# A routed expert layer on one core: tiles of 384 and 448 rows in place of 384 and 256

### What is the reference?

```python
n_tokens, d_model, E, F = 3072, 384, 8, 1024
h = np.maximum(np.maximum(x @ w1, x @ w2), x @ w3)        # dense layer, on the attention's output
x = h @ w_out
noisy_logits = x @ w_gate + np.log1p(np.exp(x @ w_noise)) * noise
top2 = np.argpartition(-noisy_logits, 2, axis=1)[:, :2]    # two experts for each of 3072 tokens
...                                                        # softmax of the two logits: top2_w
for e in range(E):
    for k in range(2):
        mask = top2[:, k] == e
        h = np.maximum(x[mask] @ w1[e], 0.0)               # 384 -> 1024
        out[mask] += top2_w[mask, k, None] * (h @ w2[e])   # 1024 -> 384
```

### What does the change do?

A tile has 384 or 448 rows (`TW`). The plan counts in units of 64 rows: the number of tiles is the units over 7, rounded up, and as many tiles as there are units beyond 6 a tile are wide. The last 64 rows of a wide tile are a group of their own with its own bank, gather, earlier results, eviction and scatter. Gathers, turning, splitting of hidden and turned rows, eviction and scatter of the half group are made for every tile; its second product is made in wide tiles only. The pieces of the next expert's weights are loaded into expert 0's three buffers and one further buffer of the same size, in place of one buffer of four pieces.

```diff
+TW = T + 64
+PARTS = TS + 1
+UNIT = 64
-RESULT = (4, 5, 7)
+RESULT = (5, 7, 6)
+HALF_RESULT = 4
...
-        xgh = sb("xgh", [P, KD, T], F32R, where=turn1)
+        xgh = sb("xgh", [P, KD, TW], F32R, where=turn1)
...
-        ew_raw = sb("ew_raw", [P, W1P + W2P], where=turn2)
+        parts = e0_raw + [sb("ew_raw", [P, PIECE], where=turn2)]
...
# GpSimd: one more gather of x, of earlier results, and one more scatter per tile
+                pool.indirect_dma_start(xg_half[:, :], None, x_rows, bass.IndirectOffsetOnAxis(ent[0:UNIT, TS, 0:1], 0),
+                                        bounds_check=FAR, oob_is_err=False).then_inc(xg_in, 16)
...
+                pool.memset(prev_half[:, :], 0.0).then_inc(prev_clear, 1)
...
# VectorE: the plan, then the splits and the eviction
-                own(dve.tensor_scalar(halves, halves, P - 1, None, ALU.add))
+                own(dve.tensor_scalar(units, units, UNIT - 1, None, ALU.add))
...
-                own(dve.scalar_tensor_tensor(packed, tiles, TS, halves, ALU.mult, ALU.subtract))
-                own.settle()
-                own(dve.tensor_tensor(packed, packed, tiles, ALU.min))
+                own(dve.scalar_tensor_tensor(packed, tiles, -(T // UNIT), units, ALU.mult, ALU.add))
+                own.settle()
+                own(dve.tensor_scalar(packed, packed, 0, None, ALU.max))
...
-                dve.scalar_tensor_tensor(gl[:, f, :], ps[f % 4][:, 0:T], 0.0, gh[:, f, :].bitcast(F32), ALU.max, ALU.subtract
+                dve.scalar_tensor_tensor(gl[:, f, :], ps[f % 4][:, 0:TW], 0.0, gh[:, f, :].bitcast(F32), ALU.max, ALU.subtract
...
+                        dve.scalar_tensor_tensor(yrow_half[:, :], ps[HALF_RESULT][0:UNIT, 0:DM],
+                                                 ent2[0:UNIT, TS, 3:4].bitcast(F32), prev_half[:, :], ALU.mult, ALU.add).then_inc(row_ok, 1)
...
# TensorE
                         mm = pe.transpose(ps[TURN[k]][:, s * P:(s + 1) * P], xg[:, s, k * P:(k + 1) * P], ident[:, :])
+                        if s == 0:
+                            pe.transpose(ps[TURN[k]][:, T:TW], xg_half[:, k * P:(k + 1) * P], ident[0:UNIT, 0:UNIT])
...
+            def half_product(par, f):
+                return three_pass(ps[HALF_RESULT][0:UNIT, 0:DM], gh[:, f, T:TW], gl[:, f, T:TW], w2h[par][:, f * DM:(f + 1) * DM],
                                   w2l[par][:, f * DM:(f + 1) * DM], f == 0, f == F2T - 1)
...
-            def tile(m, e, par, halves):
+            def tile(m, e, par, wide):
-                width = halves * P
+                width = TW if wide else T
...
+                if wide:
+                    for f in range(F2T):
+                        pe.wait_ge(gl_ok, low + f + 1)
+                        mm = half_product(par, f)
+                    mm.then_inc(o_mm, 1)
-                for s in range(halves):
-                    if s == 2:
+                for s in range(TS):
+                    if s == 1:
                         pe.wait_ge(xgl_ok, KD * (m + EARLY + 1) + 2)
```

More of the change, by code:

```diff
@@ L61 @@
 PACK = 64
+UNIT = 64
 EMPTY = 24
 EARLY = 2
-GMAX = (NTOK * 2 // P + NE + 2 * NE) // TS
+GMAX = (NTOK * 2 // UNIT + NE + (TW // UNIT - 1) * NE) // (TW // UNIT)
 NTILE = GMAX + 2
@@ L155, in build @@
         xg = sb("xg", [P, TS, DM], where=turn1)
-        xgh = sb("xgh", [P, KD, T], F32R, where=turn1)
-        xgl = sb("xgl", [P, KD, T], F32R, where=turn1)
+        xgh = sb("xgh", [P, KD, TW], F32R, where=turn1)
+        xgl = sb("xgl", [P, KD, TW], F32R, where=turn1)
         prev = sb("prev", [P, TS, DM], where=turn1)
@@ L195, in build @@
         w2l[1] = sb("w2l1", [P, W2P], F32R, where=turn2)
-        ew_raw = sb("ew_raw", [P, W1P + W2P], where=turn2)
-        gh = sb("gh", [P, F2T, T], F32R, where=turn2)
-        gl = sb("gl", [P, F2T, T], F32R, where=turn2)
+        parts = e0_raw + [sb("ew_raw", [P, PIECE], where=turn2)]
+        gh = sb("gh", [P, F2T, TW], F32R, where=turn2)
+        gl = sb("gl", [P, F2T, TW], F32R, where=turn2)
         yrow = sb("yrow", [P, TS, DM], where=turn2)
-        ent = sb("ent", [P, TS, 4], I32, where=turn2)
-        ent2 = sb("ent2", [P, TS, 4], I32, where=turn2)
-        ent3 = sb("ent3", [P, TS, 4], I32, where=turn2)
+        xg_half = sb("xg_half", [UNIT, DM], where=turn2)
+        prev_half = sb("prev_half", [UNIT, DM], where=turn2)
+        yrow_half = sb("yrow_half", [UNIT, DM], where=turn2)
+        ent = sb("ent", [P, PARTS, 4], I32, where=turn2)
+        ent2 = sb("ent2", [P, PARTS, 4], I32, where=turn2)
+        ent3 = sb("ent3", [P, PARTS, 4], I32, where=turn2)
         turn2.close()
@@ L386, in place @@
             def place(m, table):
-                return (sp.value_load(table[0:1, 0, bass.ds(m, 1)], min_val=0, max_val=NE * NTOK - ET),
+                return (sp.value_load(table[0:1, 0, bass.ds(m, 1)], min_val=0, max_val=NE * NTOK - T),
                         sp.value_load(table[0:1, 1, bass.ds(m, 1)], min_val=0, max_val=NE * NTOK))
             def load_entries(where, to, signal):
-                first, third = where
-                sp.dma_start(to[:, 0:ETS, :], all_lists[bass.ds(first, ET), :].rearrange("(s p) w -> p s w", p=P)).then_inc(signal, 16)
-                sp.dma_start(to[:, ETS:TS, :], all_lists[bass.ds(third, P), :].rearrange("(s p) w -> p s w", p=P)).then_inc(signal, 16)
+                first, last = where
+                sp.dma_start(to[:, 0:TS, :], all_lists[bass.ds(first, T), :].rearrange("(s p) w -> p s w", p=P)).then_inc(signal, 16)
+                sp.dma_start(to[0:UNIT, TS, :], all_lists[bass.ds(last, UNIT), :]).then_inc(signal, 16)
             sp.wait_ge(tile0_ok, 1)
@@ L404, in _ @@
             ng = sp.value_load(plan[0:1, 1, NE:NE + 1], min_val=NE, max_val=GMAX)
-            sp.wait_ge(xg_in, 32 * EARLY + 48)
+            sp.wait_ge(xg_in, 32 * EARLY + 16 * PARTS)
             load_entries(place(1, tile_at), ent, entG_in)
@@ L409, in _ @@
                 load_entries(place(m, tile_at), ent2, entS_in)
-                sp.wait_ge(xg_in, 32 * EARLY + 48 * (m + 2))
+                sp.wait_ge(xg_in, 32 * EARLY + 16 * PARTS * (m + 2))
                 load_entries(place(m + 2, tile_at), ent, entG_in)
-                sp.wait_ge(prev_in, 48 * (m + 1))
+                sp.wait_ge(prev_in, 16 * PARTS * (m + 1))
                 load_entries(place(m + 1, tile_at), ent3, entP_in)
-            sp.wait_ge(xg_in, 32 * EARLY + 48 * (ng + 2))
+            sp.wait_ge(xg_in, 32 * EARLY + 16 * PARTS * (ng + 2))
             sp.sem_inc(passed, 1)
@@ L418, in _ @@
             sp.sem_inc(passed, 1)
-            sp.wait_ge(rows_out, 32 * EARLY + 48 * ng)
+            sp.wait_ge(rows_out, 32 * EARLY + 16 * PARTS * ng)
             sp.sem_inc(passed, 1)
@@ L571, in gather_rows @@
                                             bounds_check=FAR, oob_is_err=False).then_inc(xg_in, 16)
+                pool.indirect_dma_start(xg_half[:, :], None, x_rows, bass.IndirectOffsetOnAxis(ent[0:UNIT, TS, 0:1], 0),
+                                        bounds_check=FAR, oob_is_err=False).then_inc(xg_in, 16)
             def tile(m):
-                rows = LEAD + ETS * EARLY + TS * m
+                rows = LEAD + ETS * EARLY + PARTS * m
                 pool.wait_ge(row_ok, rows)
@@ L578, in tile @@
                 pool.memset(prev[:, :, :], 0.0).then_inc(prev_clear, 1)
-                pool.wait_ge(rows_out, 32 * EARLY + 48 * m)
+                pool.memset(prev_half[:, :], 0.0).then_inc(prev_clear, 1)
+                pool.wait_ge(rows_out, 32 * EARLY + 16 * PARTS * m)
                 pool.sem_inc(scattered, 1)
-                pool.wait_ge(prev_clear, m + 2)
+                pool.wait_ge(prev_clear, 2 * m + 3)
                 pool.wait_ge(entP_in, 32 * (m + 1))
@@ L587, in tile @@
                                             bounds_check=FAR, oob_is_err=False).then_inc(prev_in, 16)
+                pool.indirect_dma_start(prev_half[:, :], None, out, bass.IndirectOffsetOnAxis(ent3[0:UNIT, TS, 2:3], 0),
+                                        bounds_check=FAR, oob_is_err=False).then_inc(prev_in, 16)
                 pool.wait_ge(tr_mm, m + EARLY + 2)
@@ L591, in tile @@
                 pool.wait_ge(entS_in, 32 * (m + 1))
+                pool.wait_ge(row_ok, rows + 1)
+                pool.sem_inc(passed, 1)
+                pool.indirect_dma_start(out, bass.IndirectOffsetOnAxis(ent2[0:UNIT, TS, 1:2], 0), yrow_half[:, :], None,
+                                        bounds_check=FAR, oob_is_err=False).then_inc(rows_out, 16)
                 for s in range(TS):
-                    pool.wait_ge(row_ok, rows + s + 1)
+                    pool.wait_ge(row_ok, rows + s + 2)
                     pool.sem_inc(passed, 1)
@@ L955, in make_plan @@
                 own = Steps(dve, plan_steps, 0)
-                tiles, before, halves, packed, first, full = (plan[:, n, 0:NE] for n in range(6))
+                tiles, before, units, packed, first, full = (plan[:, n, 0:NE] for n in range(6))
```

(97 more changed lines are left out.)

### What does the profiler show before the change?

One profiled execution on the slowest core, in us unless ns is written; L12 is line 12 of the kernel. 1 busy time (PEld: TensorE's weight loads), 2 busy tenths in 40 slices (PEclk: granted clock), 3 DMA queues, 4 the chain that ended last, 5 costly groups with the idle time before them and its releaser, 6 DMA issues. The chain is left out here.

```text
span 895.5 us, 19589 instructions
## 1 busy us (share of the span) xinstructions
PE 872.0 (97%) x6566; PEld 852.6 (95%) x6567; DVE 450.9 (50%) x1100; ACT 270.9 (30%) x520; POOL 391.7 (44%) x380
## 2 busy tenths in 40 slices
PE   7998999999999999999989999999999999999996
PEld 6997999999999999999989999999999999999996
DVE  7573554637564654636463564452525435264321
ACT  4441322223131223225412443231414233143211
POOL 5254244344253533325444555453534526355442
PEclk8999999999999999999999999999999999999999
DMA  9693222222222221032215432623426252442221
GB/s 228 159 305 93 65 53 63 60 56 58 63 51 58 59 60 38 1 120 67 46 46 168 147 120 49 187 62 119 137 56 183 78 187 72 128 142 69 63 78 51
DMA packets 103765, 86.08 MB, mean 96 GB/s; under 512 B 60634, under 2 KB 93090, under 8 KB 103696
## 3 DMA queue, kind: packets, MB, share of 16 engines
q1 hardware_dynamic: 82704, 31.56, 15.0%
q0 software_dynamic: 12416, 26.28, 9.5%
q10 hardware_dynamic: 8576, 27.33, 9.4%
HBM read 70.46 MB, written 21.35 MB: 103 GB/s over the span
## 5 line engine op out<-in xcount | busy, mean ns | idle before, releaser
L1413 PE MATMUL ps<-yh,wh 128*128 128x384 f32 x432 | 148.3, 343 | 1.6 <-ACT x_sb L1198 0.8
L1304 ACT ACTIVATE gh<-ps 128x384 fp32r<-128x384 f32 x136 | 66.9, 492 | 265.8 <-PE ps L1415 253.5
L1413 PE MATMUL ps<-xgh,w1h 128*128 128x384 f32 (+1 forms) x456 | 145.7, 320 | 1.2 <-issue 1.2
L1414 PE MATMUL ps<-xgl,w1h 128*128 128x384 f32 (+1 forms) x456 | 145.8, 320 | 0.9 <-issue 0.9
L1415 PE MATMUL ps<-xgh,w1l 128*128 128x384 f32 (+1 forms) x456 | 145.8, 320 | 0.2 <-issue 0.2
L1415 PE MATMUL ps<-yh,wl 128*128 128x384 f32 x432 | 145.1, 336 | 0.0
L1414 PE MATMUL ps<-yl,wh 128*128 128x384 f32 x432 | 145.1, 336 | 0.0
L1063 DVE SCALAR_TENSOR_TENSOR gl<-ps,gh 128x384 fp32r<-128x384 f32 x136 | 75.9, 558 | 131.2 <-ACT gh L1304 119.8
L1413 PE MATMUL ps<-w2h,gh 128*128 128x384 f32 x408 | 138.3, 339 | 2.0 <-DVE gl L1057 2.0
L1414 PE MATMUL ps<-w2l,gh 128*128 128x384 f32 x408 | 136.5, 335 | 0.0
L1415 PE MATMUL ps<-w2h,gl 128*128 128x384 f32 x408 | 136.5, 335 | 0.0
(11 more groups left out here) (200 smaller groups left out, 1490.9 us busy)
## 6 DMA issues: line engine op xcount, KB each, us to landing
ew_raw<-ew ACTq DMA_DIRECT2D x28, 768.0 KB, 5.7
v_sb<-vN SPq DMA_DIRECT2D x24, 192.0 KB, 3.2
out<-zrow SPq DMA_DIRECT2D x1, 4608.0 KB, 16.0
x_rows<-x_sb ACTq DMA_DIRECT2D x8, 576.0 KB
kn_sb<-kN SPq DMA_DIRECT2D x20, 192.0 KB, 2.8
k_raw<-kT SPq DMA_DIRECT2D x48, 72.0 KB, 2.0
wraw<-moe_w SPq DMA_DIRECT2D x6, 576.0 KB, 6.9
e_raw<-ew SPq DMA_DIRECT2D x4, 768.0 KB
```

The lines of the kernel that those rows point to most:

```text
L1304: act.activation(gh[:, f, :], ps[f % 4][:, 0:T], ACT.Relu).then_inc(gh_ok, 1)
L1413: pe.matmul(o, ah, bh, start=start, stop=False)
L1414: pe.matmul(o, ah, bl, start=False, stop=False)
```

### How long did it take before?

| | before |
|---|---|
| median of three runs | 888.93 us |
| profiled execution | 897.52 us |
| its span | 895.5 us |
| TensorE matmul busy (PE) | 872.0 us, 97% |
| TensorE weight load (PEld) | 852.6 us, 95% |
| VectorE (DVE) | 450.9 us, 50% |
| ScalarE (ACT) | 270.9 us, 30% |
| GpSimd (POOL) | 391.7 us, 44% |
| granted TensorE clock, mean | 0.991 |

### Did it help?

Change in run time: +1.2%.

| | before | after |
|---|---|---|
| median | 889.81 us (6 runs) | 899.02 us (6 runs) |
| lowest to highest | 886.49 to 891.99 us | 897.52 to 905.6 us |
| ratio, 95% interval | | 1.0124, [1.0097, 1.015] |
| span of the profiled execution | 895.5 us | 896.4 us |
| VectorE busy | 450.9 us | 453.3 us |

The change makes the kernel slower by 1.24%, where 0.5% faster was forecast. The two profiled spans hide this: the profiled execution of before took 897.52 us, more than any of its six timed runs, and reached its first turn at 475.00 us, where a run of the same kernel, changed only from that turn on (the last experiment), reached it at 466.05 us. So the two traces are compared from that first turn on, not by their spans.

What follows compares the result with a forecast made beforehand. TensorE was taken to set the end from 491 us on. Tiles -7.7, half transposes and plan step +3.2 and +0.2, sum -4.3 us: 884.6 us, range 882.3 to 888.2.

Steps and rivals of the forecast that it cites:

- TensorE sets the end, so only the count and width of its matmuls matter: From 491 us on TensorE never idles and tiles follow without a gap, so only matmul count and width count.
- The price of three half transposes, 0.13 to 0.27 us a turn: Every turn: three half transposes cost 0.13 us if half as long, 0.27 if not; sixteen turns 2.1 to 4.3 us.
- The forecast step of a full one: In a turn: nine transposes take 0.98 us, one alone 272 ns, so a step is 0.089 us.
- The plan: Two experts of seven groups, 384, 256 and 256 rows, become 384 and 448 if they have at most 832 rows.
- The saving, 7.7 us: Tiles of two experts: two narrow tiles, 35.92 us, become a wide one, 32.07 us; 3.85 us saved an expert.
- The half group: Wide tile's second product: streams the same 384 columns of weights as a full group, so adds 4.16 us.
- The 64 further columns of the first product: Wide tile's first product: 128 columns are worth 3.86 us, so 64 more add 1.93 us.
- The splits, transfers, weight buffers and the plan's steps, off the path: Longer splits stay hidden, extra DMAs fall on GpSimd, other buffers change nothing; the plan's extra step costs perhaps 0.2 us.
- The strongest way to the slower side, two wide tiles in one expert: One of two experts holds over 832 rows: 6.1 us more than forecast, end at 890.7 us; slower overall 0.07.

Runs made afterwards that it cites:

- the last experiment: The kernel before with only three 64-row transposes added to each of its 18 turns, into columns nothing reads: 908.5 us median, ratio 1.0209.

### Why was the prediction wrong?

The main cause: in every turn the change puts three transposes with 64-row stationary operands between transposes of 128 rows, and each of them costs TensorE 0.35 us (1.06 us a turn, which is the transposing of the next tile's rows: 1.96 for 0.90 us, read from the starts of the matmuls). The kernel turns 16 times, so this takes 17.0 us, against 6.8 us that the new tiles save. The sum is +10.2 us; the traces say +10.4 from the first turn on, the medians +9.2 (899.02 against 889.81 us). The runs that show it: without these transposes (the last 64 rows of a wide tile then come from stale data) the changed kernel took 883.23 us; with them made 128 rows high, and with 128 moving columns, it took 889.1 us; with the three put one after the other, 893.45 us; and added alone to the kernel before they took it from 890.9 to 908.5 us.

Point by point:

- **"TensorE sets the end, so only the count and width of its matmuls matter"**: the first half was right, the second is the step that failed. What a matmul costs depends also on its neighbour. A transpose of 64 rows starts 0.06 to 0.11 us after another of its kind, but 0.20 us after a full one; the next full one starts 0.15 to 0.20 us after it and the one behind that 0.16 us, where full ones are 0.11 us apart. The trace of the kernel before had this price: in the attention stage a full transpose starts 0.20 us after a matmul with a 48-row stationary operand (and 128 moving columns, so few moving columns are not needed for it), and the next 0.16 us after that.
- **The price of three half transposes, 0.13 to 0.27 us a turn**: it was taken from a run of nine equal full transposes (0.98 us in the chain of waits, one of 272 ns), scaled by size. Measured: 1.06 us, four times the upper bound. That bound was the price of three full ones, and full ones are in fact cheaper than half ones: 0.33 us for three (1.23 against 0.90 us a turn, when the half ones were made full). The forecast step of a full one was low too: by the starts it is 0.11 us, not 0.089, because the 0.98 us of the chain begin behind the start of the first transpose. Sixteen turns were forecast at 2.1 to 4.3 us and took 17.0.
- **The plan**: right. Two experts had three tiles (384, 256, 256 rows) and now have 384 and 448.
- **The saving, 7.7 us**: 6.8 us. The half group was forecast at 4.16 us and measured 4.16. The 64 further columns of the first product were forecast at 1.93 us a tile from the step between 256 and 384 columns, and took 2.40. The matmuls of 448 columns start evenly, 0.206 us apart with no wait between, so the difference is their own length. Before the change, matmuls of 400 columns already stood 0.181 us apart against 0.173 for 384: 0.5 ns a column, which for 64 columns and 72 matmuls gives 2.3 us.
- **The splits, transfers, weight buffers and the plan's steps, off the path**: right for the tiles. Without the half transposes a plain tile took 25.95 us (25.98 before), with all of these in place, and VectorE's split grew from 558 to 624 ns. One transfer was on the path once: TensorE waited 1.4 us for the new gather at the first turn, a wait that the kernel before does not have. It cost about 1.1 us: from the first turn of the early tiles to there the changed kernel took 38.39 us, and the kernel before with the extra transposes alone 37.30.
- **The strongest way to the slower side, two wide tiles in one expert**: it did not occur; the loss came by a way that the prediction had not named. Its range ended at 888.2 us.

The Trainium skill has a sentence that bears on this: TensorEngine Tiling (Array Packing), section Key Properties, says "Changing tiling mode (not just tile) drains the TensorE", and its list of modes has 64 rows as a mode of its own. For the transposes the traces agree in kind: 0.20 us in and 0.15 to 0.20 us out, for 0.11 us between full ones, and 0.06 to 0.11 us between half ones. The same list has 128 rows by 64 columns as a mode too, and there the traces do not speak with one voice: the half group's second product (128 rows, 64 columns) paid nothing. In the attention stage a stationary operand of 128 rows and 48 columns did, 0.20 us for 0.11 on the way in. The traces do not show the mode itself, so that the array was drained for a change of mode is the page's account; what the runs show is the price.

The medians of two variants lie above what their turns say: 889.1 us for 887 (full height) and 893.45 for 890 (one after the other). By the traces, one of each kernel, most of this lies ahead of the second turn. From there to the last eviction the traces give 397.22 us for the kernel before, 395.70 for the full-height variant and 398.50 for the other: -1.5 and +1.3 us, where 6.8 us of saving and 15 turns of 0.33 and 0.48 us give -1.8 and +0.4 (the second has one idle stretch of TensorE of 0.7 us that no wait explains). The changed kernel gives 406.47 us, +9.3 for a sum of +9.1. Up to the first turn TensorE's work is the same in all six kernels, and yet the five profiled runs other than that of the kernel before reached it at 463.94 to 466.67 us; and the kernel before, measured beside the variants, had a median 1.1 us higher (890.9 for 889.81).

What stays open: the rest of these microseconds, and why a matmul's length grows faster beyond 384 columns than up to there.

### What carries over to other kernels?

Price a small matmul by the starts of it and of its neighbours, and never by its size alone: a 64-row stationary operand between 128-row ones cost 0.35 us where a full one cost 0.11. Look first for a place in the old trace where the engine already makes the same switch. If a part tile has to be turned, pad it to 128 rows with something harmless (889.1 us for 899.02 here), or do all short ones in one run (893.45 us). Even so this change was then no faster than the kernel before, clear of noise. And a cost that is paid at every tile (here 16 turns) must be set against a saving that only some tiles bring (here two).

### What did the hardware show that was not expected?

- A transpose with half the rows and half the columns was over three times as dear as the full one in the same place (0.35 against 0.11 us), although both have the same length in the profile (0.27 us). The cost stands in the distance of the starts and as idle time of the weight loads, 0.17 to 0.23 us ahead of the half one, while TensorE's matmul rows show no idle time at all.
- A stationary operand of 64 columns and full height did not cost this. The half group's second product has stationary operands of 128 rows and 64 columns, and it pays nothing of the kind. TensorE in order of time, kernel after, first matmuls of a half group behind a full transpose:

```profile
539.84 0.42 PE L1438 MATMUL ps<-w2h,gh 128*64 128x384 f32 x1
540.10 0.34 PE L1439 MATMUL ps<-w2l,gh 128*64 128x384 f32 x1
540.28 0.33 PE L1440 MATMUL ps<-w2h,gl 128*64 128x384 f32 x1
```

  The steps are 0.26 and 0.18 us, the same as for a full group behind a turn before (0.26 and 0.18 us, from 579.88 us on), and the whole half group took 4.16 us, as a full one does. But this is no rule: in the attention stage of the kernel before, the first matmul with a stationary operand of 128 rows and 48 columns starts 0.20 us after a full-height, full-width one, where 0.11 us is usual. What separates the two cases no run here shows.
- A first-product matmul of 448 columns took 0.206 us a step in the wide tile, against 0.173 us for 384 and 0.120 us for 256 columns: the last 64 columns cost more each (0.51 ns) than the 128 before them (0.42 ns).
